# Attention products of a linear-attention and two-MLP kernel on TensorE tiles of 64 rows and 32 columns

### Which function is being tuned?

```python
# q, k, v, f_logit: (4, 8, 768, 48); x: (3072, 384); w_in: (384, 2048); w_out: (2048, 384)
f = 1.0 / (1.0 + np.exp(-f_logit))
for t in range(S):
    state = f[:, :, t, :, None] * state + einsum('bhd,bhe->bhde', k[:, :, t], v[:, :, t])
    y[:, :, t] = einsum('bhd,bhde->bhe', q[:, :, t], state)
x = y.transpose(0, 2, 1, 3).reshape(B * S, H * D)
r = np.maximum(x @ w_in, 0.0)              # first layer
x = (r * r) @ w_out
h = x @ w2_in                              # second layer
sp = np.where(h > 20.0, h, np.log1p(np.exp(np.minimum(h, 20.0))))
out = (h * np.tanh(sp)) @ w2_out
```

### Which lines change?

In jobs 4 to 22 the results, the increments and the scores of the next job are computed on tiles of 64 rows and 32 columns. What was summed over 128 rows of tokens is cut into two halves of 64 rows. Even and odd pairs of heads go to two banks of PSUM: in the first half the lower rows of the array serve the even pairs and the upper rows the odd ones, halfway they swap. The rows of the results are laid out in another order, which the input's weights and the loads of the fallback path follow. The copies that read the results out are cut in four pieces on each of ScalarE and VectorE, the additions to the state in four instead of two, and VectorE now splits the result before it updates the state. The increments share a bank with the results.

```diff
@@ ScalarE and VectorE
+    PIECES = [(0, GAP, P, 0, 2), (1, 0, GAP, 0, 2), (0, 0, GAP, 2, 3), (1, GAP, P, 2, 3)]
+        def half_bank(j, odd):
+            return begin[j + 1] % 2 if odd else k_bank(j)
...
             def x1_hi(j):
                 act.wait_ge(s_["y_done"], j + 1)
                 wait(act, s_["h1_done"], NF * (j // B - 1))
...
+                for odd, lo, hi, d0, d1 in PIECES:
+                    nc.scalar.activation(x[lo:hi, d0:d1, :], ps_rows(j, odd)[lo:hi, 0:d1 - d0, :], ACT.Copy,
+                                         scale=-1.0).then_inc(s_["xs_hi"], 1)
...
                 if j >= B:
-                    for par in range(2):
-                        ins = nc.vector.tensor_tensor(new[par], new[par], add[par], ALU.add)
+                    for odd in range(2):
+                        for par, (lo, hi) in enumerate(ROWS):
+                            pairs = new[par][:, odd::2, :]
+                            ins = nc.vector.tensor_tensor(pairs, pairs, ps_added(j, odd)[lo:hi, :, :], ALU.add)
...
+                for i, (odd, lo, hi, d0, d1) in enumerate(PIECES):
+                    dve.wait_ge(s_["xs_hi"], 4 * j + i + 1)
+                    part = x[lo:hi, :, d0:d1, :]
+                    ins = nc.vector.scalar_tensor_tensor(out=part[:, 1, :, :], in0=ps_rows(j, odd)[lo:hi, 0:d1 - d0, :], scalar=-1.0,
+                                                         in1=part[:, 0, :, :].bitcast(F32), op0=ALU.mult, op1=ALU.subtract)
+                ins.then_inc(s_["xs_split"], 1)
...
                 if (j := job(k, 1, -1)) is not None:
+                    x1_lo(j)
                     state(j)
-                    x1_lo(j)
@@ TensorE
                     pe.wait_ge(s_["xs_split"], j - 1 if j > B + 1 else 1)
+                    if j > B + 1:
+                        pe.wait_ge(s_["s_ready"], min(j - 1, NJ - B))
...
+            def from_state_half(j, turn):
+                for left in range(2):
+                    for i in range(2):
+                        for e, (lo, hi) in enumerate(PAR):
+                            odd = (e + turn) % 2
+                            n = 2 * i + odd
+                            to = Q * (LEFT if left else MAIN)[n]
+                            at = Q if left else 2 * Q * e
+                            nc.tensor.matmul(ps_rows(j, odd)[to:to + Q, 0 if left else e, :], st[lo:hi, j % B, n, at:at + Q],
+                                             qb[lo:hi, j % 3, n, :], start=turn == 0, stop=False, skip_group_check=True,
+                                             tile_position=(lo, to))
+            def result_half(j, half):
+                v = v_rows(j)
+                for e in range(2):
+                    for left in range(2):
+                        for i in range(2):
+                            for lo in (0, HC):
+                                odd = (lo // HC + half) % 2
+                                n = 2 * i + odd
+                                to = Q * (LEFT if left else MAIN)[n]
+                                at = Q - Q * e if left else Q * e
+                                ins = nc.tensor.matmul(ps_rows(j, odd)[to:to + Q, 0 if left else e, HC * half:C],
+                                                       v[lo:lo + HC, 2 * n + e, at:at + Q], am[lo:lo + HC, j % 2, e, n, HC * half:C],
+                                                       start=False, stop=half == 1, skip_group_check=True, tile_position=(lo, to))
+            def increments_half(j, half):
+                for i in range(2):
+                    for q in range(4):
+                        for lo in (0, HC):
...
+                            ins = nc.tensor.matmul(ps_added(j, odd)[to:end, i, :], key_rows(j)[lo:lo + HC, n, to:end],
+                                                   v[lo:lo + HC, 2 * n + q // 2, v0:v1], start=False, stop=half == 1,
+                                                   skip_group_check=True, tile_position=(lo, to))
+            def scores_half(j, later):
+                for n in range(NP):
+                    at = HC * ((n + later) % 2)
+                    for i in range(2):
+                        to = at + Q * i
+                        for par, (lo, hi) in enumerate(PAR):
+                            ins = nc.tensor.matmul(ps_a(j, par)[to:to + Q, n, HC * later:C], kt[lo:hi, j % 2, n, to:to + Q],
+                                                   qb[lo:hi, j % 3, n, HC * later:C], start=True, stop=True, skip_group_check=True,
+                                                   tile_position=(lo, to))
+            def values_and_scores(j):
+                values_ready(j)
+                pe.wait_ge(s_["r1_ready"], begin[j + 1] + 1)
+                from_state_half(j, 0)
+                if j < NJ - B:
+                    increments_half(j, 0)
+                pe.wait_ge(s_["a_out"], j + 1)
+                result_half(j, 0).then_inc(s_["first_halves_done"], 1)
+                pe.wait_ge(s_["kt_ready"], j + 2)
+                pe.wait_ge(s_["qt_ready"], j + 2)
+                scores_half(j + 1, 0)
+                pe.wait_ge(s_["first_halves_done"], j - B + 1)
+                from_state_half(j, 1)
+                if j < NJ - B:
+                    increments_half(j, 1).then_inc(s_["kv_done"], 1)
+                result_half(j, 1).then_inc(s_["y_done"], 1)
+                scores_half(j + 1, 1).then_inc(s_["a_done"], 1)
...
                 if (j := job(t, 2, -1)) is not None:
                     pe.wait_ge(s_["s_ready"], min(j + 1, NJ - B))
+                    pe.wait_ge(s_["xs_split"], j + 1)
...
-                if (j := job(k, 0, -1)) is not None:
-                    values(j)
-                    increments(j)
-                if (j := job(k, 0, 0)) is not None:
-                    scores(j)
+                if job(k, 0, 0) == B:
+                    scores(B)
+                elif (j := job(k, 0, -1)) is not None:
+                    if in_halves(j):
+                        values_and_scores(j)
+                    else:
+                        values(j)
```

More of the change, by code:

```diff
@@ L56, in attention_ffn @@
     SPLIT = NF * (NCH - 1)
+    MAIN = [2, 0, 3, 1]
+    LEFT = [0, 2, 1, 3]
+    PIECES = [(0, GAP, P, 0, 2), (1, 0, GAP, 0, 2), (0, 0, GAP, 2, 3), (1, GAP, P, 2, 3)]
     assert N == 512 and NF == 16 and DM == 3 * P and NJ == 24 and H == 8 and D == Q + Q // 2
@@ L169, in ps_sums, with in_halves, ps_rows, ps_added @@
             return ps[0:R, (0, 1, 4, 7)[j], :].rearrange("p (n t) -> p n t", t=C)
-        def kv_bank(j):
-            return (3, 3, 6, 6)[j] if j < B else begin[j + 1] % 2
         def ps_kv(j):
             at = 256 if j in (1, 3) else 0
-            return ps[:, kv_bank(j), at:at + NP * D].rearrange("p (n c) -> p n c", c=D)
+            return ps[:, (3, 3, 6, 6)[j], at:at + NP * D].rearrange("p (n c) -> p n c", c=D)
+        def in_halves(j):
+            return B <= j < NJ - 1
+        def half_bank(j, odd):
+            return begin[j + 1] % 2 if odd else k_bank(j)
+        def ps_rows(j, odd):
+            return ps[:, half_bank(j, odd), 0:2 * C].rearrange("p (d t) -> p d t", t=C)
+        def ps_added(j, odd):
+            return ps[:, half_bank(j, odd), 2 * C:2 * C + 2 * D].rearrange("p (n c) -> p n c", c=D)
         def halves(x):
@@ L194, in attention_ffn @@
             exped inv_f scanned logged p_ready ends_kept kt_ready gp_ready qp_ready qt_ready pc_ready
-            kT_done kT_out a_done a_out y_done kv_done s_added s_ready
+            kT_done kT_out a_done a_out first_halves_done y_done kv_done s_added s_ready
             mx_kept mx_out mx_in mx_reduced flag_ready
@@ L333, in load_chunk_by_heads @@
                 for h in range(H):
-                    sp.dma_start(x[Q * (h % 4):Q * (h % 4) + Q, h // 4, :], cols[D * h:D * h + Q, :]).then_inc(semaphore, 16)
+                    at = Q * MAIN[h // 2]
+                    sp.dma_start(x[at:at + Q, h % 2, :], cols[D * h:D * h + Q, :]).then_inc(semaphore, 16)
                 for h in range(H):
-                    sp.dma_start(x[Q // 2 * h:Q // 2 * h + Q // 2, 2, :], cols[D * h + Q:D * h + D, :]).then_inc(semaphore, 16)
+                    at = Q * LEFT[h // 2] + Q // 2 * (h % 2)
+                    sp.dma_start(x[at:at + Q // 2, 2, :], cols[D * h + Q:D * h + D, :]).then_inc(semaphore, 16)
             def load_x2(c):
@@ L545, in x1_hi @@
                 wait(act, s_["h1_done"], NF * (j // B - 1))
-                nc.scalar.activation(xs[:, j // B % 2, 0, :, tokens(j)], ps_y(j), ACT.Copy, scale=-1.0).then_inc(s_["xs_hi"], 1)
+                x = xs[:, j // B % 2, 0, :, tokens(j)]
+                if not in_halves(j):
+                    nc.scalar.activation(x, ps_y(j), ACT.Copy, scale=-1.0).then_inc(s_["xs_hi"], 4)
+                    return
+                for odd, lo, hi, d0, d1 in PIECES:
+                    nc.scalar.activation(x[lo:hi, d0:d1, :], ps_rows(j, odd)[lo:hi, 0:d1 - d0, :], ACT.Copy,
```

(57 more changed lines are left out.)

### Where does the old version spend its time?

One profiled execution on the slowest core, in us unless ns is written; L12 is line 12 of the kernel. 1 busy time (PEld: TensorE's weight loads), 2 busy tenths in 40 slices (PEclk: granted clock), 3 DMA queues, 4 the chain that ended last, 5 costly groups with the idle time before them and its releaser, 6 DMA issues.

```text
span 882.5 us, 16260 instructions
## 1 busy us (share of the span) xinstructions
PE 873.4 (99%) x6282; PEld 724.2 (82%) x6282; DVE 596.8 (68%) x1054; ACT 594.8 (67%) x1026; POOL 61.4 (7%) x71
## 2 busy tenths in 40 slices
PE   8999999999999999999999999999999999999998
PEld 7788888888888888888888888888888888888886
DVE  6978545455444444342244799999898898898886
ACT  6776564554546555544566887887887887877874
POOL 0222111111111111110000000000000000000000
PEclk9999999999999999999999999999999999999999
DMA  9654221122112111100232201101001001000101
GB/s 260 205 154 129 65 81 45 44 81 73 60 45 80 45 45 60 44 13 1 92 107 90 89 19 37 37 0 37 36 1 37 36 1 37 36 0 1 37 1 36
DMA packets 25088, 50.60 MB, mean 57 GB/s; under 512 B 2674, under 2 KB 3442, under 8 KB 25010
## 3 DMA queue, kind: packets, MB, share of 16 engines
q1 hardware_dynamic: 25010, 49.56, 17.8%
HBM read 40.11 MB, written 9.44 MB: 56 GB/s over the span
## 4 chain that ended last, share of the span: by engine, by line
PE 98%; DMA 1%; SPq 0%; issue 0%; ACT 0%; DVE 0%; ACTq 0%
PE ps L1074 45%; PE ps L1091 44%; PE ps L1048 2%; PE ps L1018 2%; PE ps L1044 2%; PE ps L996 1%; PE ps L1064 1%; DMA work<-fkq 1%; SPq L287 0%; PE ps L993 0%; PE ps L1002 0%; SPq L300 0%; DVE work L749 0%; ACT work L500 0%; ACT work L541 0%
## 5 line engine op out<-in xcount | busy, mean ns | idle before, releaser
L1074 PE MATMUL ps<-xs,w_hi 128*128 128x512 f32 x1152 | 359.1, 393 | 0.0
L1074 PEld LDWEIGHTS ps<-xs,w_hi 128*128 128x128 f32 x1152 | 213.0, 188 | 43.6 <-issue 0.2
L1091 PE MATMUL ps<-g_hi,w_lo 128*128 128x512 f32 x576 | 224.1, 389 | 0.0
L1074 PE MATMUL ps<-xs,w_lo 128*128 128x512 f32 x576 | 224.1, 389 | 0.0
L1091 PE MATMUL ps<-g_hi,w_hi 128*128 128x512 f32 x576 | 224.1, 389 | 0.0
L1091 PE MATMUL ps<-g_lo,w_hi 128*128 128x512 f32 x576 | 224.1, 389 | 0.0
L834 DVE TENSOR_TENSOR g_lo<-gb,g_hi 128x512 fp32r<-128x512 f32 x96 | 68.0, 708 | 214.4 <-ACT gb L567 214.4
L562 ACT ACTIVATE rb<-ps 128x512 f32<-128x512 f32 x96 | 57.3, 597 | 159.7 <-PE ps L1074 159.7
L1074 PEld LDWEIGHTS ps<-xs,w_lo 128*128 128x128 f32 x576 | 108.1, 188 | 22.7
L1091 PEld LDWEIGHTS ps<-g_lo,w_hi 128*128 128x128 f32 x576 | 108.1, 188 | 22.5
L1091 PEld LDWEIGHTS ps<-g_hi,w_lo 128*128 128x128 f32 x576 | 108.1, 188 | 22.4
(11 more groups left out here) (82 smaller groups left out, 747.6 us busy)
## 6 DMA issues: line engine op xcount, KB each, us to landing
work<-fkq SPq DMA_DIRECT2D x68, 224.0 KB, 3.4
stage<-w SPq DMA_DIRECT2D x24, 384.0 KB, 3.1
work<-v_tok SPq DMA_DIRECT2D x22, 256.0 KB, 3.7
x_scratch<-yo SPq DMA_DIRECT2D x6, 768.0 KB, 3.8
xs<-x_scratch SPq DMA_DIRECT2D x6, 768.0 KB, 4.8
out<-work SPq DMA_DIRECT2D x17, 256.0 KB, 2.1
yo<-w SPq DMA_DIRECT2D x8, 384.0 KB, 5.0
work<-f_tok SPq DMA_DIRECT2D x4, 224.0 KB, 3.7
```

Source lines behind the costliest of these rows:

```text
L1074: ins = nc.tensor.matmul(bank, w[:, f, k * P:(k + 1) * P], xs[:, half, part, k, :], start=k == 0 and i == 0, stop=k == KT - 1 and i == 2)
L1091: ins = nc.tensor.matmul(ps[:, 5 + d, :], w[:, f, cols], g[:, slot, :], start=f == 0 and i == 0, stop=f == NF - 1 and i == 2)
```

### How long did it take before?

| what | value |
| --- | --- |
| time, median of 3 runs | 885.65 us (884.94 to 886.38) |
| span of the profiled execution | 882.5 us |
| PE busy | 873.4 us, 99% |
| PEld busy | 724.2 us, 82% |
| DVE busy | 596.8 us, 68% |
| ACT busy | 594.8 us, 67% |
| PE's share of the chain that ended last | 98% |
| of it the layers' products, L1074 and L1091 | 45% and 44% |
| TensorE's granted clock | 9 in tenths (90% or more) in every slice |
| attention instructions on PE: L1044, L1048, L1064, L1018 | 480, 768, 640, 768 |

### What was predicted before the run?

It took TensorE to bound the kernel: 0.34 us saved in each of 19 jobs, 6.5 us, less about 1.5 us given back for added waits, led to 880.6 us, between 874 and 892.

### Faster or slower?

Run time went up by 2.8%.

The changed kernel takes 909.52 us (908.13 to 915.71, 5 runs) beside 884.94 us for the kernel before in the same rounds: ratio 1.028, 95% interval 1.026 to 1.030. It is 24.6 us slower where 4 to 5 us less had been forecast.

What follows compares the result with a forecast made beforehand.

Steps and rivals of the forecast that it cites:

- TensorE bounds the kernel: Whole kernel: 98% of the chain that ended last lies on TensorE, so attention product time moves the end almost one for one.
- The count of 224 instructions for 120: Attention products of a changed job: 32, 64, 64 and 64 instructions where there were 24, 32, 32 and 32.
- The issue floor is not seen and lies at or below 10.5 ns: TensorE issue: densest increments start 10.5 ns apart, near their four-tile bound of 10, so issuing costs at most that.
- 2.5 us a job: Attention products of a late first-layer job: 2.5 us taken instead of 2.84, between 2.63 and 2.31, with slack at the edges.
- a saving of 0.34 us in each of 19 jobs: Jobs 4 to 22: faster attention products save 0.34 us each, 6.5 us in all.
- 1.5 us for the added waits: Given back for the earlier relu wait and for four copies and four subtractions ahead of the second next up product.
- 2 us or more of products to hide behind: Both added waits, for the relu and for the copies and subtractions, have about this much product time covering them.
- The strongest way to the other side: Issuing 64-row instructions takes 15 ns: 3.36 us a job, 0.52 more, kernel 895 us; slower by over 0.2% given 0.27.

### Why was the prediction wrong?

It forecast 880.6 us, between 874 and 892; the kernel takes 909.52, 24.6 us more than before.

The main cause is one that the forecast did not contain: the supply of instructions. A window went from 120 to 224 matmul instructions, with their weight loads from 240 to 448, in the same 2.86 us. They arrive in blocks of 256. Where TensorE paused it passed the second block edge about 3.4 us after the first, and it had reached it after about 1.7. In the profiled execution that stopped TensorE 15 times, 23.0 us together, always at the same place modulo 256 and always until 1.2 to 1.6 us after the end of the transfer that brought the next block. Four of these halts were followed by 3.4 us at half the granted clock, 6.8 us more; the other executions, with a mean granted clock of 0.994 to 0.998 for 0.989, had less of that. The kernel before ran 240 in a window and never paused in one. It did pause twice, by 1.2 and 1.0 us and at the same place modulo 256, in the dense products of the jobs that run ahead of the layers, so the limit could have been seen before the change. With 64 instructions put in at the start the pauses moved to other windows and kept their place modulo 256 (914.1 us). With copies of tiny products put into the kernel before, no half and no wait added, they appeared there, and it took 915.3 us. With layer products between the halves and nothing else changed, they went but for one of 0.65 us and some under 0.5, and the change took 896.7 us; with nine between and the order of the next tiles adapted 894.1.

Step by step:

- That TensorE bounds the kernel and that its products move the end one for one: right. Even the pauses came through in full.
- The count of 224 instructions for 120: right, and this was the number to stop at. It was priced by how fast TensorE can take instructions. What it takes to bring it 448 in a row stood in the sum at nothing, without a reason; that is the step that failed. It cost 23.0 us in pauses and up to 6.8 in half clock behind them.
- "The issue floor is not seen and lies at or below 10.5 ns", and from it 2.5 us a job: this term was mis-sized. The window took 2.86 us for 2.84. The 96 long instructions took 1.39 us for 1.29, but the 128 short ones 1.47 for about 1.2: with eight tiles increments start 10.6 ns apart, no faster than they did with four, and scores of 64 columns 14 ns apart up to the next shape. So what was to be a saving of 0.34 us in each of 19 jobs was 0.02 us of loss in 16, and 0.28 us of gain in the three jobs without increments: about 0.5 us in all for 6.5. (Those three have windows of 2.50 us before, not the 2.84 that the sum took for all 19.) What halves save in the state products (0.22) and results (0.1), they lose in increments (0.22) and scores (0.1).
- "1.5 us for the added waits": they cost nothing that the trace shows. But "2 us or more of products to hide behind" hid how thin it is: the copies, subtractions and the state took 3.7 us, with 4.08 us of products to cover them. Once the second halves ran 2 us later, TensorE waited 1.6 to 1.7 us in each of the first sixteen windows and the kernel took 917.3 us.
- The strongest way to the other side was right in its sign and wrong in its cause: instructions of 64 rows at 15 ns each, evenly, 3.36 us a window. They ran at 12.8 ns, and the windows that took longer did so by a halt of up to 2.3 us at one instruction. Its 895 us and the end of the range at 892 were 14.5 and 17.5 us too low.

So even with perfect supply the change is worth next to nothing here, by these windows about 0.5 us. The change for the last three jobs alone, where no pause arises, took 884.6 us beside 884.9.

What stays open: what decides when the transfer of a block begins (from 0.3 us before to 1.5 us after the passing of the edge before, in the fifteen pauses), why TensorE goes on only 1.2 to 1.6 us after its end, and why half clock followed some pauses and not others. In the three kernels with many pauses it followed 8 of the 15 that lasted 1.69 us or more, one of 1.69 among them, and it did not follow one of 2.01.

### What carries over to other kernels?

Before splitting products to fill more tiles, count the instructions with their weight loads: if TensorE gets through 256 of them in less than about 2 us, expect a pause. In the ten traces, from 45 us on, it reached an edge within 2.1 us of passing the one before 40 times, and stood still each time, by 0.3 to 2.3 us; of 10 edges reached after 2.1 to 2.8 us three cost 0.8 to 1.4 us and the others little or nothing. Wider spacing is no guarantee: the two pauses of the kernel before came at edges reached after 4.8 and 3.6 us, where the transfer had begun only 3.3 and 2.0 us after the edge before. The pauses read as "issue" in the waits, a place that is constant modulo 256 gives them away, and the end of a transfer on the instruction queue just ahead of each confirms them; layer products between the dense parts remove most of them. And a product of few columns gains nothing from more tiles once its instructions start some 10 ns apart.

### What did the runs show of the hardware that was not expected?

- Instructions come to TensorE in transfers of 16 KB, 256 instructions; TensorE never passed an edge between blocks sooner than 1.0 us after the end of the block's transfer, which took 0.9 to 1.4 us beside the pauses; where it paused it went on 1.0 to 1.6 us after that end. In the changed kernel that was 2.4 to 3.8 us behind the edge before, mostly about 3.4; edges reached after 2.1 to 2.3 us were in another run passed almost at once.
- Small products with their weight loads start at best 8.4 ns apart (4 columns, tiles of 128 rows by 32 columns), and 10.6 ns apart at 48 columns on 64 rows.
- A change of tile shape behind products of 64 or 128 columns cost about 0.2 us (0.63 for 0.44, 0.52 for 0.31).
- Of 15 pauses of TensorE of 1.69 to 2.28 us in three kernels, 8 were followed by 3.4 us at 1.2 GHz; sixteen waits of 1.6 to 1.7 us, one in each of the first sixteen windows of another run, were followed by none.
